# A router's tie rule, its inverse tables, feature stores and input folds rearranged in one fused FFT and two-MoE kernel

## The diff under test

Four edits. (1) The rule that keeps one expert where a token has equal best logits is dropped from `name8`; instead the eighth naming is counted too, and its surplus raises the flag. The search's chunks become 24, 24, 20 and 10 tokens wide, and the eighth `gate_rows` and its copy move behind the inverse. (2) The second one-hot table of the inverse is made by ScalarE from the first one. (3) A feature item's two halves are stored by one DMA, from a ring of six slots. (4) The folds of batch 1 come behind item 1 and the next ones each an item later or at the same item as before (`FOLDS_AT`), and GpSimd waits for both even folds of batch 1 before its odd ones.

```diff
-CHUNKS = 3
+CHUNKS = (0, 24, 48, 68, N // P)
...
+    put("part_lane", p / (np.arange(NT1) + 1.0)[None, :])
...
-        NST = 4
+        NST = 6
...
+        FOLDS_AT = {1: (2, 3), 2: (4,), 3: (5,), 4: (6,), 5: (7,)}
...
-                eng.wait_ge(s_wlow[u], 16 * (g // NST))
-                eng.wait_ge(s_wmir[u], 16 * (g // NST))
+                eng.wait_ge(s_stored[u], 16 * (g // NST))
...
-                sp.dma_start(spectrum[g * P:(g + 1) * P], st_low[:, u]).then_inc(s_wlow[u], 16)
-                sp.dma_start(spectrum[(NB + g) * P:(NB + g + 1) * P], st_mir[:, u]).then_inc(s_wmir[u], 16)
+                sp.dma_start(spectrum.rearrange("(h g p) d -> g p h d", h=2, p=P)[g], store[:, u]).then_inc(s_stored[u], 16)
...
-                if n == 0:
-                    pool.wait_ge(s_even, 2)
+                if n in (0, 2):
+                    pool.wait_ge(s_even, n + 2)
...
-                for c in range(CHUNKS):
-                    pe.wait_ge(s_above, n * CHUNKS + c + 1)
-                    for j in range(c * NT1 // CHUNKS, (c + 1) * NT1 // CHUNKS):
+                for c in range(len(CHUNKS) - 1):
+                    pe.wait_ge(s_above, n * (len(CHUNKS) - 1) + c + 1)
+                    for j in range(CHUNKS[c], CHUNKS[c + 1]):
...
-                new_count(ph)
+                new_count(ph, ind8)
                 gate_rows(ph)
-            gate_rows(E - 1)
+            new_count(E - 1, hot8)
...
             inverse(0, NT1, T1)
+            gate_rows(E - 1)
...
-                if n < 6:
-                    edges(2 + n)
+                for m in FOLDS_AT.get(n, ()):
+                    edges(m)
...
+            for e in range(E - 1):
+                gates_out(e)
+            for j in range(NT1):
+                if j % HOTS == 0:
+                    act.wait_ge(s_hot, j // HOTS + 1)
+                u = j % (2 * HOTS)
+                ins = act.activation(hot_q[:, u, 1, :], hot_q[:, u, 0, :], ACT.Copy, scale=cc("part_lane")[:, j:j + 1])
+                if j % HOTS == HOTS - 1 or j == NT1 - 1:
+                    ins.then_inc(s_lanes, 1)
+            gates_out(E - 1)
...
-                if n < 6:
-                    fold(2 + n)
+                for m in FOLDS_AT.get(n, ()):
+                    fold(m)
...
-                link(dve.tensor_tensor(hot8[:], hot8[:], each_j(prefer_b), ALU.mult))
-                link(dve.tensor_reduce(first_b[:, 0:NT1], hot8[:], AX.X, ALU.max))
-                link(dve.tensor_tensor(hot8[:], hot8[:], each_e(first_b), ALU.is_equal))
...
-            link(dve.tensor_reduce(move[:], surs[:, 0:E - 1], AX.X, ALU.max))
+            name8(src)
+            link(dve.tensor_scalar(new_b[:, 0:NT1], taken[:, 0:NT1], 0.0, None, ALU.is_gt))
+            dve.tensor_tensor(hot8[:], hot8[:], each_e(new_b), ALU.mult).then_inc(s_new, 1)
+            dve.wait_ge(s_new_ps, E)
+            link(dve.tensor_reduce(cnt[:], bank[2][:, 0:E * 6].rearrange("p (j e) -> p e j", e=E), AX.X, ALU.add))
+            link(dve.tensor_tensor_reduce(excess[:], cnt[:], left[:], 1.0, -FAR, ALU.subtract, ALU.max,
+                                          surs[:, E - 1:E]))
+            link(dve.tensor_reduce(move[:], surs[:], AX.X, ALU.max))
             link(dve.tensor_scalar(flag[:], move[:], 0.0, None, ALU.is_gt))
             dve.sem_inc(s_flag, 1)
-            name8(src)
-            link(dve.tensor_scalar(new_b[:, 0:NT1], best[:, 0:NT1], -0.5 * FAR, None, ALU.is_gt))
-            link(dve.tensor_tensor(hot8[:], hot8[:], each_e(new_b), ALU.mult))
...
-                    dve.tensor_scalar(hot_q[:, u, 0, 0:q], iota_b[:, 0:q], hi, float(j + 1), ALU.is_equal, ALU.mult)
-                    ins = dve.tensor_scalar(hot_q[:, u, 1, 0:q], iota_b[:, 0:q], hi, cc("lane"),
-                                            ALU.is_equal, ALU.mult)
+                    ins = dve.tensor_scalar(hot_q[:, u, 0, 0:q], iota_b[:, 0:q], hi, float(j + 1), ALU.is_equal, ALU.mult)
```

More of the change, by code:

```diff
@@ L90 @@
       ("sign", 1), ("lane", 1), ("lane2", 1), ("valid", TPE), ("beyond", TPE), ("span", G2 + 1),
-      ("fresh4", E * (1 + GT)), ("fresh2", E * 3), ("parts", PROBES * ROUNDS)]
+      ("part_lane", NT1), ("fresh4", E * (1 + GT)), ("fresh2", E * 3), ("parts", PROBES * ROUNDS)]
 COL = {}
@@ L199, in build_program @@
         half = fft("half", "p (u k) -> p u k", u=3)
-        NST = 4
+        NST = 6
         s0 = spot["xlow"][0]
-        st_low = arena[:, s0:s0 + NST * D].rearrange("p (u d) -> p u d", u=NST)
-        st_mir = arena[:, s0 + NST * D:s0 + 2 * NST * D].rearrange("p (u d) -> p u d", u=NST)
+        store = arena[:, s0:s0 + NST * 2 * D].rearrange("p (u h d) -> p u h d", u=NST, h=2)
         WE = DCH * F + FCH * D
@@ L293, in build_program @@
         passes = sb("passes", [PROBES, E], BF16)
-        prefer_b = sb("prefer_b", [P, E], BF16)
         new_b = sb("new_b", [P, T1], BF16)
@@ L356, in build_program @@
         s_out = [sem("s_out_act"), sem("s_out_dve")]
-        s_wlow = [sem(f"s_wlow{u}") for u in range(NST)]
-        s_wmir = [sem(f"s_wmir{u}") for u in range(NST)]
+        s_stored = [sem(f"s_stored{u}") for u in range(NST)]
         s_wlast, s_llast = sem("s_wlast"), sem("s_llast")
@@ L366, in build_program @@
         s_slow, s_slow_given, s_slow_tot, s_slow_pre = (sem(n) for n in ("s_slow", "s_slow_given", "s_slow_tot", "s_slow_pre"))
+        s_lanes = sem("s_lanes")
         s_hot, s_hot_used = sem("s_hot"), sem("s_hot_used")
@@ L432, in feature_out @@
             if g >= NST:
-                eng.wait_ge(s_wlow[u], 16 * (g // NST))
-                eng.wait_ge(s_wmir[u], 16 * (g // NST))
+                eng.wait_ge(s_stored[u], 16 * (g // NST))
             lv = logits[:, 0:E * NT1].rearrange("p (h j e) -> p h j e", e=E, h=2)[:, :, g, :]
-            copy(st_low[:, u], bk[:, 0:D])
+            copy(store[:, u, 0], bk[:, 0:D])
             copy(lv, bk[:, XC:RC].rearrange("p (h e) -> p h e", h=2))
-            copy(st_mir[:, u], bk[:, D:0:-1]).then_inc(s_out[n % 2], 1)
+            copy(store[:, u, 1], bk[:, D:0:-1]).then_inc(s_out[n % 2], 1)
         @block.sync
@@ L496, in _ @@
             for u in range(NST):
-                sp.wait_ge(s_wmir[u], 16 * len(range(u, NB, NST)))
+                sp.wait_ge(s_stored[u], 16 * len(range(u, NB, NST)))
             sp.dma_start(spectrum[B * HALF:N:HALF], last_x[:]).then_inc(s_wlast, 16)
@@ L611, in _ @@
             for u in range(NST):
-                pool.wait_ge(s_wlow[u], 16 * len(range(u, NB, NST)))
-                pool.wait_ge(s_wmir[u], 16 * len(range(u, NB, NST)))
+                pool.wait_ge(s_stored[u], 16 * len(range(u, NB, NST)))
             pool.wait_ge(s_wlast, 16)
@@ L816, in above_count, with new_count @@
                           stop=True).then_inc(s_move_ps, 1)
-            def new_count(ph):
+            def new_count(ph, tokens):
                 pe.wait_ge(s_new, ph + 1)
                 for j in range(0, NT1, G):
-                    mm = pe.matmul(bank[2][:, 0:E * G], ones_b[:], ind8[:, j:j + G, :], start=(j == 0), stop=(j + G >= NT1))
+                    mm = pe.matmul(bank[2][:, 0:E * G], ones_b[:], tokens[:, j:j + G, :], start=(j == 0), stop=(j + G >= NT1))
                 mm.then_inc(s_new_ps, 1)
@@ L850, in inverse @@
                     if j % HOTS == 0:
-                        pe.wait_ge(s_hot, base + j // HOTS + 1)
+                        pe.wait_ge(s_lanes, base + j // HOTS + 1)
                     mm = pe.matmul(bank[2][:, 0:2 * q], hot_r[:, j % (2 * HOTS), :],
@@ L1026, in _, with gates_out @@
             act.sem_inc(m1.y, 2)
-            for e in range(E):
+            def gates_out(e):
                 act.wait_ge(s_gates_ps, e + 1)
                 act.copy(gates2[:, e], bank[3][:, 0:FCH * LG].rearrange("p (f g) -> p f g", f=FCH)).then_inc(s_gates, 1)
+            for e in range(E - 1):
[8 more added lines that the diff above has]
+            gates_out(E - 1)
             def x_out(e, s, k, chunks):
@@ L1245, in _ @@
             dve.memset(first78[:], 1.0)
-            dve.tensor_copy(prefer_b[:], cc("prefer"))
             link(dve.memset(left_open[:], float(CAP)))
@@ L1275, in search @@
                 low, nxt = (floors[(r + u) % 2][:] if r + u else floor[:] for u in range(2))
-                for c in range(CHUNKS):
-                    j0, j1 = c * NT1 // CHUNKS, (c + 1) * NT1 // CHUNKS
+                for j0, j1 in zip(CHUNKS, CHUNKS[1:]):
                     dve.tensor_tensor(above[:, j0:j1, :], best[:, j0:j1, None].to_broadcast([P, j1 - j0, PROBES]),
```

## The computation

```python
X = np.fft.fft(np.fft.fft(x, axis=1), axis=2).real      # (4, 2496, 256)
x = X.reshape(9984, 256)
logits = x @ w_gate                                     # first MoE, E = 8
for idx in np.argsort(-logits.flatten()):               # best logit first
    tok, e = idx // E, idx % E
    if assigned[tok] >= 0 or counts[e] >= 9984 // E: continue
    assigned[tok] = e; counts[e] += 1
out[mask_e] = np.maximum(x[mask_e] @ w1[e], 0) @ w2[e]   # F = 1024
# second MoE on out: e = argmax(x @ w_gate2), the same two products,
# times softmax(x @ w_gate2)[e] * sigmoid(x @ w_output_gate2)[e]
```

## Where the time went without the edit

| what | number |
|---|---|
| profiled execution | 1482.26 us, span 1480.5 us |
| PE busy | 1295.9 us (88%) |
| DVE busy | 736.6 us (50%) |
| ACT busy | 314.5 us (21%) |
| POOL busy | 557.8 us (38%) |
| first feature matmul, first routing reduction (L1238) | 121.02 us, 164.99 us |
| first and last round of the first phase's search begin | 173.98 us, 193.09 us |
| seventh closing count (L822) | 369.79 us |
| position arithmetic behind the branch begins (L1422) | 390.68 us |
| table building of the inverse | 394.53 to 435.49 us |
| first x_turn matmul of expert 0 (L865) | 445.15 us |

### One profiled run, no edit

How to read it: one execution, slowest core, us unless ns; L and a number is a source line. 1 busy time by engine, 2 the same in 40 slices (tenths; PEclk the granted TensorE clock), 3 DMA queues, 4 the chain that set the end, 5 groups by cost and what they waited for, 6 DMA issues and landing times.

```text
span 1480.5 us, 31159 instructions
## 1 busy us (share of the span) xinstructions
PE 1295.9 (88%) x10750; PEld 1193.2 (81%) x10751; DVE 736.6 (50%) x2063; ACT 314.5 (21%) x762; POOL 557.8 (38%) x556
## 2 busy tenths in 40 slices
PE   5899556766439999999999999599999999999996
PEld 4567355655418999989999899599999999999996
DVE  2913687877783444554445543453433333444332
ACT  0102100000003323333233332212222222222221
POOL 3800150000015465564755646151244233454411
PEclk9999755555559999999999999799999999999998
DMA  9604620110001222322223222131123222223110
GB/s 339 207 1 143 220 87 30 43 45 30 30 12 60 79 64 72 96 75 79 70 67 100 71 79 74 48 100 43 36 73 101 73 71 75 69 69 97 43 46 22
DMA packets 71349, 116.17 MB, mean 78 GB/s; under 512 B 8408, under 2 KB 51169, under 8 KB 71264
## 3 DMA queue, kind: packets, MB, share of 16 engines
q1 hardware_dynamic: 47488, 72.36, 14.7%
q0 software_dynamic: 11808, 31.03, 6.3%
q10 hardware_dynamic: 11968, 11.63, 2.8%
HBM read 81.83 MB, written 34.45 MB: 79 GB/s over the span
## 4 chain that ended last, share of the span: by engine, by line
PE 69%; DVE 15%; issue 1%; POOL 1%; DMA 1%; POOLq 0%; ACT 0%; ACTq 0%; DVEq 0%
PE bank L871 21%; PE bank L873 21%; PE bank L872 21%; DVE arena L1278 6%; PE bank L811 2%; PE bank L865 1%; PE bank L952 1%; DVE hot_q L1441 1%; PE bank L802 1%; DVE hot_r L1439 1%; DVE hot_q L1440 1%; POOL weights_low L577 1%; DVE arena L1285 0%; DVE arena L1297 0%; DVE arena L1266 0%
## 5 line engine op out<-in xcount | busy, mean ns | idle before, releaser
L871 PE MATMUL bank<-weights_high,hT_high 128*128 (+1 forms) x1328 | 387.1, 291 | 2.7 <-DVE hT_low L1669 2.7
L872 PE MATMUL bank<-weights_low,hT_high 128*128 (+1 forms) x1328 | 379.4, 286 | 0.0
L873 PE MATMUL bank<-weights_high,hT_low 128*128 (+1 forms) x1328 | 379.0, 285 | 0.0
L871 PE MATMUL bank<-xT_high,weights_high 128*128 128x256 f32 (+1 forms) x1072 | 334.4, 312 | 2.2 <-DVE xT_low L1657 1.3
L873 PE MATMUL bank<-xT_high,weights_low 128*128 128x256 f32 (+1 forms) x1072 | 331.6, 309 | 0.0
L872 PE MATMUL bank<-xT_low,weights_high 128*128 128x256 f32 (+1 forms) x1072 | 330.9, 309 | 0.0
L871 PEld LDWEIGHTS bank<-weights_high,hT_high 128*128 128x128 f32 x1328 | 251.2, 189 | 2.9 <-issue 2.9
L873 PEld LDWEIGHTS bank<-weights_high,hT_low 128*128 128x128 f32 x1328 | 251.5, 189 | 0.0
L872 PEld LDWEIGHTS bank<-weights_low,hT_high 128*128 128x128 f32 x1328 | 250.7, 189 | 0.0
L871 PEld LDWEIGHTS bank<-xT_high,weights_high 128*128 128x128 f32 x1072 | 204.1, 190 | 16.8 <-DVE hT_low L1488 3.3
L873 PEld LDWEIGHTS bank<-xT_high,weights_low 128*128 128x128 f32 x1072 | 203.2, 190 | 11.3
(11 more groups left out here) (233 smaller groups left out, 1473.2 us busy)
## 6 DMA issues: line engine op xcount, KB each, us to landing
arena<-middle ACTq DMA_DIRECT2D x44, 258.0 KB
spectrum<-arena SPq DMA_DIRECT2D x78, 128.0 KB, 1.9
arena<-in_w2a_t SPq DMA_DIRECT2D x8, 1024.0 KB, 4.9
raw<-in_w1a SPq DMA_DIRECT2D x8, 1024.0 KB, 5.3
raw<-in_w2a SPq DMA_DIRECT2D x8, 1024.0 KB, 5.6
raw<-in_w1b SPq DMA_DIRECT2D x8, 1024.0 KB, 4.9
raw<-in_w2b SPq DMA_DIRECT2D x8, 1024.0 KB, 5.6
arena<-in_x SPq DMA_DIRECT2D x4, 768.0 KB, 4.7
```

What stands on the lines that cost most here:

```text
L871: pe.matmul(out_, a[0], b[0], start=start, stop=False)
L872: pe.matmul(out_, a[0], b[1], start=False, stop=False)
L873: return pe.matmul(out_, a[1], b[0], start=False, stop=stop)
```

## On the chip

The kernel now needs 2.3% less time.

The changed kernel takes 1448.33 us, the median of four runs (1447.49 to 1449.02), against 1482.59 us for the kernel before (four runs; the 1482.62 us further up is the median of three of them). The ratio is 0.9769, 95% interval [0.9752, 0.9786]: 34 us less, and not the 45 us that were forecast. The time lies 1.3 us above the range.

The account below looks back on a forecast made before the run. Up to 445 us a chain of VectorE steps with short TensorE replies was taken to bound the kernel, savings coming off nearly one for one: 5 + 3 + 15 + 5 + 7 + 10 = 45 us, giving 1437.5 us, range 1429 to 1447.

Parts of the forecast that it names:

- The step that failed outright: FFT: with GpSimd held until both even folds of batch 1 are done, TensorE's 5.92 us gap nearly closes, 5 us saved.
- the odd parts: FFT: GpSimd's later odd parts may take back some of the closed 5.92 us gap; 5 us counted.
- Naming and search: Routing: three instructions leave each phase, 2.1 us seven times, 15 us; a last chunk of ten tokens saves 5 us.
- the term of 5 us: Search: a smaller last chunk shortens TensorE's tail, 0.17 us saved in each of 28 rounds.
- Behind the seventh count: Branch: the eighth gate product moves into 9 us of idleness before the first gathered rows and costs nothing, 7 us saved.
- The inverse: Inverse: removing one table from VectorE saves 10 us, limited by the two-group ring through VectorE, ScalarE and TensorE.
- the 15 us that the prediction gave to VectorE alone: Inverse: saving in a 41 us stretch if VectorE alone counted; the two-group ring cut it to 10 us.
- The feature stores: Features: 40 items take 44 us, partly waiting for store slots; a wider ring and half the DMA issues save 3 us.
- The other side: Branch: two equal best logits raise the flag, exact search runs, about 2100 us; slower by over 0.2% given 0.03.

## Review

### Why the prediction was wrong

The direction and the kind of gain were right: what left the chain before the experts came off the end, and the experts' part stayed within 0.6 us. The sum was not: 45 us were counted and 34 came. The main cause of the measured gain is the shorter routing, 16.6 of the 34 us between the first naming and the seventh count, most of it from the dropped tie rule (with the rule put back alone the kernel took 1460.75 us, 12.4 more), with 8.2 us from the inverse, 5.4 us before the routing, all of it from the feature stores, and 4.5 us behind the seventh count.

**The step that failed outright** was that TensorE's wait for the even folds of batch 1 nearly closes once GpSimd is held back until both are done, for 5 us. The gap of 5.92 us did close, and one of 6.20 us opened 5 us behind its old end. With the fold edit alone on the kernel before, the time was 1482.15 against 1481.09 us: no gain. TensorE has three pairs of banks and needs each item joined before it takes a pair again. In VectorE's order the joining of item 3 stood behind fold 4, whose input arrived only at 47.9 us; it came at 53.67 instead of about 38 us, and TensorE stood 6.2 us. I had looked at who would end the first wait and not at the next one on that engine. With the same folds ordered behind items 4 to 7 the kernel took 1439.36 us, 9.0 us less than the change gives, with GpSimd's new wait still in, so the odd parts, which the prediction named as what might take some back, were not the cause. Closed in earnest, the gap was worth more than the 5 us counted: 6.2 us of standing and 2.2 us at half the clock behind it. The Trainium skill says under "PSUM — Partial Sum Buffer", section "Engine vs sequencer instructions", that the queues of VectorE, ScalarE and GpSimd are strictly first in, first out; the trace agrees, since a joining that was ready stood behind a fold that was not.

**Naming and search, 20 us forecast, 16.6 measured.** That the tie rule's 2.14 us leave each phase was counted as if the next round could start that much earlier. But TensorE had a gate product of 6.8 us behind each closing count. Before, it ended at 265.1 us, and TensorE then still stood 1.15 us until VectorE's first comparisons were ready, so it cost nothing. When the naming lost 2.14 us, this slack was used up and the product became the wait. With the product cut into pieces behind the search rounds the phase fell from 25.66 to 24.93 us, and the kernel by 4.4 us; with the tie rule put back a phase grew by 1.48 us, not 2.14. The unequal chunks saved 0.23 us a round, against 0.17 forecast, but only in rounds two to four of a phase, since the first round's counts wait for the gate product. In the first phase they cost more than they save: with equal chunks that phase is 1.1 us shorter. There GpSimd's weight splitting runs beside VectorE, and a round's comparisons took 5.93 us in four pieces against 4.39 in three. With equal chunks put back alone the kernel took 1450.99 us, so the term of 5 us was worth 2.7.

**Behind the seventh count, 7 us forecast, 4.5 measured.** The prediction kept 13 of the 19.8 us between the seventh count's end and TensorE's totals matmul; 15.3 stayed. That the eighth product costs nothing behind the inverse came out right, but not for the reason given. TensorE's idle stretch there was not 9 us but 5.46 (435.94 to 441.40 us, before the first `x_turn` pair), and the product takes 6.92 us: it now makes the first pair 1.1 us late. The chain there runs through GpSimd's gathers, though, and the fourth pair starts 9.2 us behind the inverse's last product both times. With the product put back before the flag the kernel took 4.3 us more. What I left out were 2.98 us in which VectorE has nothing after its jump over the exact search. They were there before (2.97 us), hidden beside the eighth product, and no row that I priced contained them. The eighth count also waited some 0.9 us for the seventh product.

**The inverse, 10 us forecast, 8.2 measured.** With the second table made by ScalarE, the ring of two groups of tables was seen rightly as the limit, and only the size of the saving was off. Two groups pass through VectorE, ScalarE (1.12 us) and TensorE (0.73 us), 3.31 us per 8 tokens against 4.25 before (41.45 us for 78); 10 us less would have asked for 3.2. A third group brought 7.3 us more, 1441.04 us; the stretch is then 26.08 us, VectorE's own pace, and the 15 us that the prediction gave to VectorE alone are there.

**The feature stores, 3 us forecast, 5.8 measured.** The features waited for store slots. The one store with six slots, alone on the kernel before, took 1475.26 us, ratio 0.9959. I took only part of the waits as removable; in fact all of them went, and the stage runs at TensorE's pace (37.6 of 39 us busy). Six slots with the two old stores brought 2.0 us.

In sum: 5 us counted for folds that gave none, and 3.4, 2.5 and 1.8 us too much in the three later stages, against 2.4 to 2.8 us too little in the features; 0.6 us came on in the experts.

The other side, the flag raised by equal logits, did not occur: the exact search's instructions are not in the trace.

### What to carry to other kernels

When an instruction leaves a chain, ask what the other engines did in its time: work that was hidden becomes the next wait once its slack is used up, and the trace before already shows that slack (here TensorE's 1.15 us of idleness behind the gate product, against 2.14 us taken out). A closed gap is worth its length only if the engine's next wait doesn't move in; follow the in-order queue of the engine that feeds it, one wait further. And when a stage is handed to a third engine, count the ring's turn, not the engines' busy times: one more group of buffers here was worth nearly as much (7.3 us) as the move itself (8.2 us).

### What the runs showed of the hardware

A gap on TensorE cost more than its length. After 6.2 us of idleness its granted clock stood at 0.50 (1.2 GHz) from 54.67 to 59.0 us, where the same work without the gap had 1.00; 9 matmuls took the time of 18, another 2.2 us.

Keeping TensorE busier in the routing did not bring the clock back: with the gate products in pieces the engine was busy 18.3 of 25 us from 242 to 267 us, with short matmuls, and the granted clock was 0.50 throughout, as it was with 17.7 of 25 us in the changed kernel.

VectorE's comparisons took 2.9 us a round alone and 4.39 us in three pieces or 5.93 us in four while GpSimd split weights: here the fourth piece went with 1.2 to 1.5 us more in each of two rounds, where without GpSimd it cost 0.05 us. The Trainium skill says in the "GPSIMD Engine Reference", section "Specifications", that GpSimd's interfaces to SBUF are shared with VectorE and contended by VectorE's instructions with two SBUF inputs. The trace agrees: the comparison reads two such inputs, and a fold, which reads two as well, takes 4.05 us beside GpSimd and 0.95 us without it.

The jump over the arm with the exact search left VectorE without an instruction for 2.8 to 3.0 us, with the scan behind the jump or in front of it. Whether the length of the arm matters was not tried.
